# An attention scan with two MLPs behind it: the second MLP in 512-token units with a token-major down projection, and another hand-over inside the first MLP

### Which function is being tuned?

```
# attention: B, H, S, D = 4, 8, 768, 48; a complex-decay linear recurrence over S
for t in range(S):
    S_re, S_im = ar * S_re - ai * S_im + outer(k[t], v[t]), ar * S_im + ai * S_re
    y[t] = q[t] @ S_re
x = y as [3072 tokens, 384]
# MLP1: 384 -> 2048 -> 384
h = x @ w_in;  r = maximum(h, 0);  x1 = (r * r) @ w_out
# MLP2: 384 -> 1536 -> 384
g = x1 @ w_gate;  val = x1 @ w_val
out = (g * sigmoid(g) * val) @ w_out2
```

### Which lines change?

MLP2 takes units of `UT2` = 512 tokens (`NU2` = 6 units). Its tiles are widened to 512 columns, and each gate or value matmul streams 512 columns. The down projection is turned round: a 128-token slice of `p` is the stationary operand and a row of `wo` (384 columns) streams, so that the result comes out token-major in four banks, 4 to 7; 12 matmuls a step instead of 9, and a semaphore increment for each bank. `y2T`, `evac_acc2` and `transposes2` are gone. ACT copies banks 4 and 6 to `o_sb` (`results_even`), DVE banks 5 and 7 (`results_odd`), both at j = 1 of the next unit; the last unit is stored with one DMA for each 128 tokens.

In MLP1, ACT runs `split_x(NU - 1)` right behind the relu of unit 6's last up (`LAST_UP`), ahead of `evac_acc(NU - 2)`, and the ups of unit 7 use bank 3 for odd j and bank 4 for even j, so that an up waits for the relu of the step two before.

```diff
+    CP2 = 4
+    UT2 = CP2 * CH
+    NU2 = TOK // UT2
...
-        x2 = C("x2", [P, KT3, UT])
...
+        x2 = C("x2", [P, KT3, UT2])
...
-        y2T, o_sb = C("y2T", [P, KT3, UT]), C("o_sb", [P, CPU, DM])
-        silu0 = C("silu0", [P, NF2, UT])
+        p_hi, p_lo = (C(n, [P, GR, UT2], F32R) for n in ("p_hi", "p_lo"))
+        o_sb = C("o_sb", [P, CP2, DM])
+        silu0 = C("silu0", [P, NF2, UT2])
...
+        LAST_UP = WORKS.index(("up", NF1 - 1))
+        h_bank = lambda u, j: 3 if u == NU - 1 and j % 2 else 4
...
             def store2(u):
-                sp.wait_ge(mlp2["otr"], CPU * (u + 1))
-                sp.dma_start(out_view[:, bass.ds(u * CPU, CPU), :], o_sb[:, :, :]).then_inc(mlp2["ost"], 16)
+                sp.wait_ge(mlp2["acc"], 2 * (u + 1))
+                sp.wait_ge(mlp2["odd"], 2 * (u + 1))
+                sp.dma_start(out_view[:, bass.ds(u * CP2, CP2), :], o_sb[:, :, :]).then_inc(mlp2["ost"], 16)
+
+            def store2_last(u):
+
+                for tb in range(CP2):
+                    sp.wait_ge(mlp2["odd" if tb % 2 else "acc"], 2 * u + tb // 2 + 1)
+                    sp.dma_start(out_view[:, u * CP2 + tb, :], o_sb[:, tb, :]).then_inc(mlp2["ost"], 16)
...
-            sp.wait_ge(mlp1["yst"], 16)
+            sp.wait_ge(mlp1["yst"], 16 * (-(-UT2 // UT)))
             load2(0)
...
-            def relu2(base, j):
+            def relu2(base, j, bank):
...
-                act.activation(rg[:, j % 2, :], banks[4][:, 0:UT], ACT.Relu).then_inc(mlp1["act"], 1)
+                act.activation(rg[:, j % 2, :], banks[bank][:, 0:UT], ACT.Relu).then_inc(mlp1["act"], 1)
...
-            for kind, j in WORKS[HEAD:]:
-                work_at(kind, j, NU - 2)
-            split_x(NU - 1)
+            for i in range(HEAD, len(WORKS)):
+                work_at(*WORKS[i], NU - 2)
+                if i == LAST_UP:
+                    split_x(NU - 1)
...
-            def evac_acc2(u):
-                act.wait_ge(mlp2["out"], NF2 * (u + 1))
-                act.wait_ge(mlp2["tr"], CPU * u)
-                for m in range(KT3):
-                    act.activation(y2T[:, m, :], banks[5 + m][:, 0:UT], ACT.Copy).then_inc(mlp2["acc"], 1)
+            def results_even(u):
+                act.wait_ge(mlp2["ost"], 16 * u)
+                for tb in range(0, CP2, 2):
+                    act.wait_ge(mlp2["out"], CP2 * (NF2 * (u + 1) - 1) + tb + 1)
+                    act.activation(o_sb[:, tb, :], banks[4 + tb][:, 0:DM], ACT.Copy).then_inc(mlp2["acc"], 1)
...
-            def results(u):
-
+            def results_odd(u):
                 dve.wait_ge(mlp2["ost"], 16 * u)
-                for tb in range(CPU):
-                    dve.wait_ge(mlp2["tr"], CPU * u + tb + 1)
-                    dve.tensor_copy(o_sb[:, tb, :], banks[2 + tb][:, 0:DM]).then_inc(mlp2["otr"], 1)
+                for tb in range(1, CP2, 2):
+                    dve.wait_ge(mlp2["out"], CP2 * (NF2 * (u + 1) - 1) + tb + 1)
+                    dve.tensor_copy(o_sb[:, tb, :], banks[4 + tb][:, 0:DM]).then_inc(mlp2["odd"], 1)
...
-                pe.wait_ge(mlp1["act"], base + j)
+                pe.wait_ge(mlp1["act"], base + j - (1 if u == NU - 1 and j else 0))
                 c = slice(j * P, (j + 1) * P)
+                h = banks[h_bank(u, j)][:, 0:UT]
...
-                c, dst = slice(j * P, (j + 1) * P), banks[bank][:, 0:UT]
+                c, dst = slice(j * P, (j + 1) * P), banks[bank][:, 0:UT2]
...
             def down2(u, j):
 
-                pe.wait_ge(mlp2["acc"], KT3 * u)
+                pe.wait_ge(mlp2["acc"], 2 * u)
+                pe.wait_ge(mlp2["odd"], 2 * u)
                 pe.wait_ge(mlp2["lo"], u * NF2 + j + 1)
-                for m in range(KT3):
-                    c, dst = slice(m * P, (m + 1) * P), banks[5 + m][:, 0:UT]
-                    nc.tensor.matmul(dst, wo_hi[:, j, c], p_hi[:, j % GR, :], start=j == 0, stop=False,
+                for tb in range(CP2):
+                    t, dst = slice(tb * CH, (tb + 1) * CH), banks[4 + tb][:, 0:DM]
+                    nc.tensor.matmul(dst, p_hi[:, j % GR, t], wo_hi[:, j, :], start=j == 0, stop=False,
                                      skip_group_check=True)
...
+                    nc.tensor.matmul(dst, p_lo[:, j % GR, t], wo_hi[:, j, :], start=False, stop=j == NF2 - 1,
+                                     skip_group_check=True).then_inc(mlp2["out"], 1)
...
-            transposes2(NU - 1)
```

More of the change, by code:

```diff
@@ L103, in build @@
     VS = 2
+    CP2 = 4
+    UT2 = CP2 * CH
+    NU2 = TOK // UT2
+    assert TOK % UT2 == 0 and NU2 % 2 == 0
     assert H == 8 and D == 48 and UPB == 2 and DM % P == 0 and F1 % P == 0 and F2 % P == 0
@@ L165, in build @@
         mlp1, mlp2 = ({n: sem(f"s_{n}{L}") for n in
-                       "xin xhi xlo h act g hi lo out acc yst val tr otr ost".split()} for L in (1, 2))
+                       "xin xhi xlo h act g hi lo out acc yst val odd ost".split()} for L in (1, 2))
         att = ExitStack()
@@ L451, in _ @@
             load2(3)
-            for u in range(1, NU - 3):
+            for u in range(1, NU2 - 3):
                 store2(u)
                 load2(u + 3)
[L455 to L458, removed]
+            store2(NU2 - 3)
+            store2(NU2 - 2)
+            store2_last(NU2 - 1)
+            sp.wait_ge(mlp2["ost"], 16 * (NU2 - 1 + CP2))
         @block.gpsimd
@@ L798, in _ @@
                 act.wait_ge(mlp2["h"], j + 1)
-                act.activation(silu0[:, j, :], banks[j % 4][:, 0:UT], ACT.Silu).then_inc(mlp2["act"], 1)
+                act.activation(silu0[:, j, :], banks[j % 4][:, 0:UT2], ACT.Silu).then_inc(mlp2["act"], 1)
                 if j in (1, 3, 5, 7):
@@ L811, in _ @@
             unit2(1, 1)
-            for i in range(1, NU // 2 - 1):
+            for i in range(1, NU2 // 2 - 1):
                 unit2(i * 2, 0)
                 unit2(i * 2 + 1, 1)
-            unit2(NU - 2, 0)
-            unit2(NU - 1, 1, has_next=False)
-            evac_acc2(NU - 1)
+            unit2(NU2 - 2, 0)
+            unit2(NU2 - 1, 1, has_next=False)
+            results_even(NU2 - 1)
         @block.vector
@@ L1096, in times_val @@
                 dve.wait_ge(mlp2["lo"], base + max(j - 1, 0))
-                dve.tensor_tensor(prod[:, j % 2, :], banks[bank][:, 0:UT], gates, ALU.mult)\
+                dve.tensor_tensor(prod[:, j % 2, :], banks[bank][:, 0:UT2], gates, ALU.mult)\
                     .then_inc(mlp2["g"], 1)
@@ L1117, in unit2 @@
                         low2(base, j - 1)
[L1118 to L1119 removed]
+                    if j == 1:
+                        results_odd(u - 1)
                     if j == NEXT_X and has_next:
@@ L1134, in _ @@
             unit2(1, 1)
-            for i in range(1, NU // 2 - 1):
+            for i in range(1, NU2 // 2 - 1):
                 unit2(i * 2, 0)
                 unit2(i * 2 + 1, 1)
-            unit2(NU - 2, 0)
-            unit2(NU - 1, 1, has_next=False)
-            results(NU - 1)
+            unit2(NU2 - 2, 0)
+            unit2(NU2 - 1, 1, has_next=False)
+            results_odd(NU2 - 1)
         @block.tensor
@@ L1272, in up @@
                 pe.wait_ge(mlp1["xlo"], u + 1)
-                pe.wait_ge(mlp1["act"], base + j)
+                pe.wait_ge(mlp1["act"], base + j - (1 if u == NU - 1 and j else 0))
                 c = slice(j * P, (j + 1) * P)
+                h = banks[h_bank(u, j)][:, 0:UT]
                 for k in range(KT3):
-                    nc.tensor.matmul(banks[4][:, 0:UT], win_hi[:, k, c], xhi[:, k, :], start=k == 0, stop=False)
-                    nc.tensor.matmul(banks[4][:, 0:UT], win_hi[:, k, c], xlo[:, k, :], start=False, stop=False)
-                    ins = nc.tensor.matmul(banks[4][:, 0:UT], win_lo[:, k, c], xhi[:, k, :], start=False,
+                    nc.tensor.matmul(h, win_hi[:, k, c], xhi[:, k, :], start=k == 0, stop=False)
+                    nc.tensor.matmul(h, win_hi[:, k, c], xlo[:, k, :], start=False, stop=False)
+                    ins = nc.tensor.matmul(h, win_lo[:, k, c], xhi[:, k, :], start=False,
                                            stop=k == KT3 - 1)
@@ L1422, in _ @@
             unit2(1, 1)
-            for i in range(1, NU // 2 - 1):
+            for i in range(1, NU2 // 2 - 1):
                 unit2(i * 2, 0)
                 unit2(i * 2 + 1, 1)
-            unit2(NU - 2, 0)
-            unit2(NU - 1, 1)
+            unit2(NU2 - 2, 0)
+            unit2(NU2 - 1, 1)
             for j in range(NF2 - LAG, NF2):
-                down2(NU - 1, j)
-            transposes2(NU - 1)
+                down2(NU2 - 1, j)
 def kernel(**inputs):
```

33 lines of the change are left out of this document (9 added, 24 removed).

### What does the profiler show before the change?

One profiled execution on the slowest core, in us unless ns is written; L12 is line 12 of the kernel. 1 busy time (PEld: TensorE's weight loads), 2 busy tenths in 40 slices (PEclk: granted clock), 3 DMA queues, 4 the chain that ended last, 5 costly groups with the idle time before them and its releaser, 6 DMA issues.

```text
span 1248.4 us, 27248 instructions
## 1 busy us (share of the span) xinstructions
PE 1171.6 (94%) x11112; PEld 1117.2 (89%) x11112; DVE 691.9 (55%) x1130; ACT 674.3 (54%) x1321; POOL 242.0 (19%) x269
## 2 busy tenths in 40 slices
PE   2666999999999999999999989999999999999998
PEld 1555998999999999989989979999999999999997
DVE  4899778787787787787787402342232222222222
ACT  5777777777777777777776324522122222222221
POOL 1001333323433323333433334000000000000000
PEclk9878999999999999999999979999999999999999
DMA  4322111212111122111121022400010101010000
GB/s 141 123 91 71 39 40 59 78 48 76 39 59 58 40 59 63 48 58 59 39 59 52 26 91 76 140 20 20 19 39 1 39 1 39 1 39 19 1 20 19
DMA packets 42890, 62.71 MB, mean 50 GB/s; under 512 B 3856, under 2 KB 38544, under 8 KB 42384
## 3 DMA queue, kind: packets, MB, share of 16 engines
q1 hardware_dynamic: 42768, 60.98, 15.7%
HBM read 46.77 MB, written 14.16 MB: 49 GB/s over the span
## 4 chain that ended last, share of the span: by engine, by line
PE 68%; DVE 13%; ACT 12%; issue 5%; DMA 0%; DVEq 0%; ACTq 0%; SPq 0%
PE bank L1359 8%; PE bank L1360 8%; PE bank L1361 8%; PE bank L1378 4%; PE bank L1382 4%; PE bank L1380 4%; PE bank L1276 4%; PE bank L1278 4%; PE bank L1277 4%; PE bank L1289 3%; PE bank L1293 3%; PE bank L1291 3%; PE bank L1210 3%; ACT L517 2%; PE bank L1200 2%
## 5 line engine op out<-in xcount | busy, mean ns | idle before, releaser
L1097 DVE TENSOR_TENSOR prod<-bank,silu 128x384 f32<-128x384 f32 x96 | 53.5, 557 | 285.2 <-PE bank L1361 269.2
L475 POOL CAST ghi<-rg 128x384 fp32r<-128x384 f32 x128 | 92.2, 720 | 530.5 <-ACT rg L654 530.5
L771 ACT ACTIVATE silu<-bank 128x384 f32<-128x384 f32 x84 | 41.5, 493 | 280.9 <-PE bank L1361 280.9
L477 POOL TENSOR_TENSOR glo<-rg,ghi 128x384 fp32r<-128x384 f32 x128 | 146.0, 1141 | 10.2
L1276 PE MATMUL bank<-xhi,win_hi 128*128 128x384 f32 x384 | 134.7, 351 | 7.5 <-DVE xlo L1004 3.8
L1289 PE MATMUL bank<-ghi,wout_hi 128*128 128x384 f32 x384 | 131.3, 342 | 0.0
L1278 PE MATMUL bank<-xhi,win_lo 128*128 128x384 f32 x384 | 130.6, 340 | 0.0
L1277 PE MATMUL bank<-xlo,win_hi 128*128 128x384 f32 x384 | 130.4, 340 | 0.0
L1293 PE MATMUL bank<-ghi,wout_lo 128*128 128x384 f32 x384 | 129.0, 336 | 0.0
L1291 PE MATMUL bank<-glo,wout_hi 128*128 128x384 f32 x384 | 128.7, 335 | 0.0
L651 ACT ACTIVATE rg<-bank 128x384 f32<-128x384 f32 x128 | 62.2, 486 | 69.6 <-PE bank L1278 68.7
(11 more groups left out here) (158 smaller groups left out, 2936.5 us busy)
## 6 DMA issues: line engine op xcount, KB each, us to landing
gates_sb<-in_gates SPq DMA_DIRECT2D x48, 192.0 KB, 2.4
qk_sb<-in_qk SPq DMA_DIRECT2D x24, 384.0 KB, 3.1
v_sb<-in_v SPq DMA_DIRECT2D x24, 192.0 KB, 2.6
xT_scratch<-yT SPq DMA_DIRECT2D x48, 96.0 KB, 2.1
xin<-xT_scratch SPq DMA_DIRECT2D x8, 576.0 KB, 4.1
y1T_scratch<-y1s SPq DMA_DIRECT2D x8, 576.0 KB, 3.5
x<-y1T_scratch SPq DMA_DIRECT2D x8, 576.0 KB, 4.0
out<-o_sb SPq DMA_DIRECT2D x8, 576.0 KB, 3.0
```

The lines of the kernel that those rows point to most:

```text
L477: pool.tensor_tensor(glo[:, j % GR, :], rg[:, j % 2, :], ghi[:, j % GR, :].bitcast(F32), ALU.subtract)\
```

### How long did it take before?

| | |
|---|---|
| median of 3 runs | 1250.98 us (1248.17 to 1251.94) |
| the profiled execution, its own time | 1250.42 us |
| span in the profile | 1248.4 us |
| busy: PE, PE weight loads | 1171.6 us (94%), 1117.2 us (89%) |
| busy: DVE, ACT, POOL | 691.9, 674.3, 242.0 us |
| DMA | 62.71 MB, mean 50 GB/s |
| mean granted clock of TensorE | 0.98 |

### What was predicted before the run?

TensorE was taken as the bound, in MLP2 through the number of matmuls and the distance between their starts. Terms -10.6 - 6.9 - 3.4 - 5.8 = -26.7 us gave 1224.3 us, range 1213 to 1232.

### What happened to the run time?

The kernel now needs 1.6% less time.

The changed kernel takes 1227.66 us (median, 1227.61 to 1233.14) against 1250.47 us of the kernel before in the same comparison (four runs of each); the ratio is 0.984, with a 95% interval of 0.9818 to 0.9861. So it is 1.6% faster. The forecast was 1224.3 us, in a range of 1213 to 1232. The profiled execution took 1227.61 us, with a span of 1225.8 us: 22.8 us less than before by its own time, where the sum had 26.7.

What follows compares the result with a forecast made beforehand.

Steps and rivals of the forecast that it cites:

- The hand-over: MLP1, unit 6 to 7: early split and two banks remove TensorE's idle time, half clock and two waits, -10.6 us.
- The transposes: MLP2: seven of the eight transpose sets inside it go, at 0.99 us each, -6.9 us.
- The tail: End of the span: after the last matmul only one copy and one 192 KB store remain, 3.9 us, term -3.4.
- the bound that was given with the shorter landing: End of the span: a store landing of 2.1 us, as 96 KB stores have, would make the term -3.9 us.
- Down projection: MLP2 downs: 864 matmuls as before, 384 columns streamed, which operand is stationary should not matter, term 0.
- gate and value matmuls: MLP2 ups: 1296 matmuls of 512 columns replace 1728 of 384, 226.7 ns each, term -5.8 us.
- The fixed sum for each matmul: MLP2: the 13.3 ns over the columns stay the same at 512 columns, giving 226.7 ns a matmul.
- The rivals in which the excess grows with the columns or vanishes: MLP2 ups: excess grows, term 0, 1230.1 us, chance 0.20; or vanishes, 1210 to 1207 us, chance 0.10.
- the step that with the same columns in all only what is over them decides: MLP2 ups: total columns stay equal, so columns cost nothing and the excess per matmul sets the term, -5.8 us.
- The 0.02 us for each increment: MLP2 downs: possible cost of 192 more increments, taken as 0, at worst 3.8 us.
- DVE and ACT: MLP2: both engines stay far from the bound; DVE's 512-column operations take about 0.70 us.
- The slower rival: MLP2: TensorE's clock falls to 1.2 GHz for part of it, about 1255 us or more, chance 0.03.

Runs made afterwards that it cites:

- experiment 1: Kernel before with only the MLP1 part of the change (early split, two banks for unit 7's ups): 1238.72 us against 1248.74.
- experiment 2: Changed kernel with MLP2 in eight units of 384 tokens and three banks: 1228.33 us, ratio 0.984.
- experiment 6: Changed kernel with down matmuls streaming 512 columns too (output not the reference's): MLP2 489.41 us from first to last matmul.
- experiment 3: Changed kernel with one increment for a down step, behind its last matmul, instead of four: 1229.19 us.
- experiment 4: Changed kernel with TensorE's waits for the results counters and xlo only at step 0 of a unit: 1227.62 us.
- experiment 5: Changed kernel with TensorE's steps in MLP2's units 1 to 5 taken in pairs, ups then downs: 1225.84 us, ratio 0.9816.
- experiment 7: Changed kernel with each down step of units 1 to 5 cut in two, half between gate and value: MLP2 455.86 us.
- experiment 8: Changed kernel with the early split kept but all ups of unit 7 in bank 4: attention's end to MLP2's start 63.00 us.
- the banks alone: Changed kernel with two banks for unit 7's ups but the split behind the evacuation as before: attention's end to MLP2's start 67.58 us.

### Why was the prediction right, and where it was off?

**The hand-over, -10.6 us.** Right in mechanism and size: 71.86 to 61.22 is -10.64 us. The slack was thinner than argued in one place: xlo took 1.79 us instead of 1.36 and ended at 723.86, 0.57 us ahead of TensorE, not 0.9. Down 0 came at 729.12 and glo ended at 728.90, the slack of 0.2 us that was named.

**The transposes, -6.9 us.** Right: -6.95 us between experiments 1 and 2.

**The tail, -3.4 us.** Right but a little small: 7.25 to 3.33 is -3.92 us, at the end of the bound that was given with the shorter landing: the last stores landed 1.9 to 2.0 us after their issue, not 2.6.

**Down projection, 0, and gate and value matmuls, -5.8 us.** This is the term that was mis-sized: it measured -1.11 us. The fixed sum for each matmul, the choice on which most hung, is right to a tenth of a nanosecond (13.35 against 13.3, experiment 6), and so is the down's 173.3. The rivals in which the excess grows with the columns or vanishes are both out. What failed is the step that with the same columns in all only what is over them decides. It priced each kind of matmul in a stream of its own kind and added the prices. The change also makes a stream that was of one length into one that changes length twice a step, and each such turn and return costs 67 ns. The changed kernel has 70 of these turns there and back (into MLP2 from MLP1 included, the last unit's last two downs not), 4.66 us. Without them its 1296 distances of 226.67 and 863 of 173.33 would make 443.35 us; measured are 448.01, again 4.66 more. I gave no bound for it: "nothing over" and "grows with the columns" bound the price of a matmul, not of a neighbour.

The trace of the kernel before has the effect too, outside MLP2, and I did not read it there. At the two matmuls with 88-column weight loads of the earlier trace rows and the six behind them the distances are 177 182 173 168 177 185 176 182 ns (worked out from the trace's starts), although all stream 384 columns; the last four are those of the changed kernel's downs:

```profile
585.22 0.33 PE L1289 MATMUL bank<-ghi,wout_hi 128*128 128x384 f32 x1
...
586.28 0.33 PE L1289 MATMUL bank<-ghi,wout_hi 128*128 128x384 f32 x1
```

That is 33 ns for the eight, at 19 such places, and the four distances 177 185 176 182 stand at 37 other places of attention and MLP1, among them behind 88-column transposes and where the clock comes back at 740.15. They do not stand behind the 128-column transposes of the earlier trace rows, where one distance of 265 ns is followed by 173.3 throughout. So a change of stream length is what widens the distances in MLP2, as the experiments show, but it is not the only thing that does, and the row behind the earlier trace rows starts 0.19 us later, not 0.17: that was a warning.

The 0.02 us for each increment that the prediction held against the down step was the wrong suspect too (experiment 3).

**DVE and ACT, 0.** Right: the multiply took 691 ns (0.70 forecast), and the windows show both engines below a quarter.

**The clock in MLP2.** The slower rival did not occur; the granted clock stays at 1.00. The N / 2.4 + 2.5 ns of the Trainium skill (TensorE: Matmul & The Clock Gate, Back-to-back issue gap), which the page gives as the gap of isolated matmuls, with no budget for weight loads, does not fit these matmuls at either length: the runs have N / 2.4 + 13.3 ns, 226.7 and not 215.8 at 512 columns.

In all, -10.6 - 7.0 - 3.9 - 1.1 = -22.6 us, the difference of the spans (1248.36 to 1225.80); the rest of the 22.8 lies outside them. That the total lies in the range is partly luck: the range was widened for the proportional excess and the hand-over, not for a price of turns, which took 4.7 of the 5.8 us. The total, 1227.66, lies between the forecast and that rival (1230.1), and from the total alone one could have taken the rival for the cause; the values' 226.7 ns and experiment 6 rule it out.

### What carries over to other kernels?

Where TensorE's row is full, measure the distance between starts by its place in the loop, not as a mean: a fixed price for each matmul and a price for a change of stream length look the same in a mean, and only the second can be had back by grouping steps of one length. In these runs longer streams saved 5.8 us of the fixed sum and lost 4.7 of it to the turns. The idle stretch of 3.79 us was paid twice, once as idle time and once as the slow clock behind it (stops of 0.40 to 0.67 us left the clock at 1.00), so a conversion that can go ahead of an evacuation in the queue can be worth far more than its own length; and in a tail, one increment for each bank lets copies and stores start while the last matmuls still run.

### What did the runs show of the hardware that was not expected?

- A turn from 384-column to 512-column streams widens the next nine distances by 40 ns together, the turn back the next six by 26 ns; with one length throughout MLP2 there is nothing (experiments 2 and 6). In MLP2 it is independent of operands, increments and waits (experiments 3, 4 and 5). A pair of 88-column weight loads in a stream of 384 columns makes a like pattern, 33 ns over eight distances. What in TensorE makes it stays open; no run here looks inside.
- A stop of TensorE at clock 1.00 costs its idle time and about 0.24 us more (0.40 us idle cost 0.65 in experiment 7, 0.67 us cost 0.91 in experiment 8).
- The excess over the columns is 13.3 ns for 384 and for 512 columns at 2.4 GHz, and nothing for 384 columns at 1.2 GHz.
- After an idle time of 3.79 us the low clock lasted about 12 us with two short gaps behind it, and about 5 us without them (the banks alone).
- DVE's subtraction for xlo took 1.79 us instead of 1.36 where POOL worked during its first 0.57 us (POOL's glo from 721.63, a row not shown, ends at 722.64). It is 1.78 to 1.79 in every profile with the early split and 1.34 to 1.36 in the kernel before, where POOL did nothing beside it; another cause was not excluded by a run.
